# The second layer's up projection as seven block products for each pair of chunks

## The diff under test

In the second layer two chunks (two steps) become one period. For two chunks of the inner width, two halves of the inputs and two halves of the round's tokens (256 each), the up projection is a 2 x 2 by 2 x 2 block product. It is done with seven block products in place of eight, in the Winograd form of Strassen's scheme. Four sums of weight blocks are made for each pair of chunks, by VectorE, and rounded by ScalarE with the remainders taken by GpSimd; four sums of input blocks are made once a round. TensorE does seven products, each of two input chunks in three terms on 256 columns, into halves of four PSUM banks. ScalarE copies the first product, and VectorE joins the products from PSUM into the four blocks of the result. Relu and square then read SBUF. The down products of a pair run in the period after it. VectorE now also takes the remainders of the down weights in the second layer (GpSimd before), and ScalarE rounds the square (VectorE before, through the gate, which has no effect in the second layer). The loop over the groups of a round is unrolled by rounds. The output goes through one staging tile of its own, which also holds the input sums. The first pair's sums and casts are made in the last round of the first layer.

Of the diff, allocation, semaphores, the preparation in the first layer and the last copies are left out.

```diff
+        HT = CT // 2
+        PAIRS = FC // 2
+        A11, A12, A22, S1, S2, S3, S4 = range(7)
+        T1, T3, T2, T4 = range(4)
+        SUM_ORDER = (T2, T1, T3, T4)
+        wp_hi = (sb("wp_hi", [P, 7 * HT], F32R), win_parts)
+        wp_lo = [sb(f"wp_lo{j}", [P, 7 * HT], F32R) for j in range(2)]
+        t_hi = sb("t_hi", [P, 4, CT], F32R)
+        t_lo = sb("t_lo", [P, 4, CT], F32R)
+        w_sums = sb("w_sums", [P, 4 * HT])[:]
+        C11, C12, C21, C22, U2, U4, U3, M1 = range(8)
+        h_sums = sb("h_sums", [P, 8, HT])
+        staged = sb("staged", [P, KC, CT])
...
+        PRODUCTS = ((A11, (0, 0), ps_b[:, 0:HT]), (A12, (1, 0), ps_h[:, 0, 0:HT]), (S2, T2, ps_h[:, 0, HT:]),
+                    (S1, T1, ps_h[:, 1, 0:HT]), (S3, T3, ps_h[:, 1, HT:]), (S4, (1, 1), ps_s[:, 0:HT]),
+                    (A22, T4, ps_s[:, HT:]))
...
+        def rounds_left(eng, step, period):
+            for g in range(1, NG):
+                group(step, L2 - 1, g)
+            for u in range(L2, NROUNDS):
+                peeled = NG if u == NROUNDS - 1 else NG - 1
+                for q in range(2):
+                    period(u, 0, q)
+                with eng.Fori(1, peeled) as g:
+                    for q in range(2):
+                        period(u, g, q)
+                for g in range(peeled, NG):
+                    for q in range(2):
+                        period(u, g, q)
...
+        def x_block(x, u, half, late):
+            first = tokens_of(u)[0] + late * HT
+            return x[:].rearrange("p (k n) -> p k n", n=T)[:, 2 * half:2 * half + 2, first:first + HT]
...
+            def products(u, t, slot, first):
+                for i, (w, x, bank) in enumerate(PRODUCTS):
+                    ready = 3 * t + (1 if w <= A12 else 3 if w == A22 else 2)
+                    pe.wait_ge(wp_hi_done, ready)
+                    pe.wait_ge(wp_lo_done, ready)
+                    if not isinstance(x, tuple) and first:
+                        made = 4 * (u - L2) + SUM_ORDER.index(x) + 1
+                        pe.wait_ge(t_hi_done, made)
+                        pe.wait_ge(t_lo_done, made)
+                    if isinstance(t, int) and t == 0:
+                        pe.wait_ge(relu_done, STEPS * L2)
+                    elif i == 0:
+                        pe.wait_ge(m1_copied, t)
+                    else:
+                        pe.wait_ge(combined, 4 * t - (3 if i < 3 else 0 if i < 5 else 1))
+                    for k in range(2):
+                        if isinstance(x, tuple):
+                            x_hi_part, x_lo_part = x_block(x_hi, u, *x)[:, k], x_block(x_lo, u, *x)[:, k]
+                        else:
+                            x_hi_part, x_lo_part = (t_[:, x, k * HT:(k + 1) * HT] for t_ in (t_hi, t_lo))
+                        columns = slice(w * HT + k * P, w * HT + (k + 1) * P)
+                        nc.tensor.matmul(bank, wp_hi[slot][:, columns], x_hi_part, start=(k == 0), stop=False)
+                        nc.tensor.matmul(bank, wp_lo[slot][:, columns], x_hi_part, start=False, stop=False)
+                        last = nc.tensor.matmul(bank, wp_hi[slot][:, columns], x_lo_part, start=False, stop=(k == 1))
+                    last.then_inc(m_done, 1)
+            def period(u, g, q):
+                s = STEPS * u + 4 * g + 2 * q
+                products(u, pair_of(u, g, q), q, is_first(g) and q == 0)
+                for c in ((1,) if is_opening(u, g, q) else (0, 1)):
+                    begins = is_first(g) and q == 1 and c == 0
+                    down_hi(s - 2 + c, c, CT, bank_read_of(u) if begins else None)
+                    down_lo(s - 2 + c, c, CT, is_first(g) and q == 0 and c == 1)
+            rounds_left(pe, step, period)
             last_step = NROUNDS * STEPS - 1
+            down_hi(last_step - 1, 2, CT)
+            down_lo(last_step - 1, 2, CT, False)
...
+            def cast_sum(u, x):
+                nc.scalar.copy(t_hi[:, x], staged[:, x]).then_inc(t_hi_done, 1)
+            def cast_first_row(f, slot):
+                nc.scalar.copy(part(wp_hi[slot], A11, A12), raw_weights(f)[:, 0:CT]).then_inc(wp_hi_done, 1)
+            def cast_sums(t, slot):
+                act.wait_ge(w_sums_done, 4 * t + 4)
+                nc.scalar.copy(part(wp_hi[slot], S1, S4), w_sums).then_inc(wp_hi_done, 1)
+            def cast_last(f, slot):
+                nc.scalar.copy(part(wp_hi[slot], A22), raw_weights(f + 1)[:, HT:CT]).then_inc(wp_hi_done, 1)
...
+            def split_wout_hi(s, c, f):
+                act.wait_ge(down_done, KC * (s - 1))
+                nc.scalar.copy(wout_hi[:, c], raw_weights(f + c)[:, CT:]).then_inc(wout_hi_done, 1)
+            def split_g_hi(s, c):
+                act.wait_ge(square_done, s + 1)
+                act.wait_ge(down_done, KC * (s - 1))
+                nc.scalar.copy(g_hi[:, c], square[:, c]).then_inc(g_hi_done, 1)
...
+            def squares(s, c):
+                wait(act, square_done, s)
+                nc.scalar.activation(relu[:], h_sums[:, 2 * c:2 * c + 2].rearrange("p a n -> p (a n)"), ACT.Relu
+                                     ).then_inc(relu_done, 1)
+                act.wait_ge(relu_done, s + 1)
+                act.wait_ge(g_lo_done, s - 1)
+                nc.scalar.activation(square[:, c], relu[:], ACT.Square).then_inc(square_done, 1)
+            def period(u, g, q):
+                s = STEPS * u + 4 * g + 2 * q
+                t = pair_of(u, g, q)
+                before = ahead_of(g, q, -1)
+                after = ahead_of(g, q, 1)
+                opening = is_opening(u, g, q)
+                if u > L2 and is_first(g) and q == 0:
+                    act.wait_ge(t_sums_done, 2 * KC * (u - L2 + 1))
+                    act.wait_ge(m_done, 7 * t)
+                    for x in SUM_ORDER:
+                        cast_sum(u, x)
+                if not opening:
+                    split_wout_hi(s - 2, 0, before)
+                    split_g_hi(s - 1, 1)
+                    split_wout_hi(s - 1, 1, before)
+                if is_first(g) and q == 1:
+                    for k in range(KC):
+                        if u == L2:
+                            split_y_hi(u, s - 1, k)
+                        elif k % 2 == 0:
+                            act.wait_ge(down_done, KC * (s - 3) + k + 1)
+                            nc.scalar.copy(staged[:, k], ps_y[:, k]).then_inc(y_copied[0], 1)
+                act.wait_ge(m_done, 7 * t + 1)
+                wait(act, combined, 4 * t - 3)
+                nc.scalar.copy(h_sums[:, M1], PRODUCTS[0][2]).then_inc(m1_copied, 1)
+                wait_weights(act, u, g, q, 1)
+                if opening:
+                    act.wait_ge(h_ready, STEPS * L2)
+                cast_first_row(after, 1 - q)
+                cast_sums(t + 1, 1 - q)
+                cast_last(after, 1 - q)
+                act.wait_ge(combined, 4 * t + 3)
+                squares(s, 0)
+                act.wait_ge(combined, 4 * t + 4)
+                squares(s + 1, 1)
+                split_g_hi(s, 0)
...
+            X_BLOCKS = ((0, 0), (0, 1), (1, 1), (1, 0))
+            B11, B12, B22, B21 = range(4)
+            def gather(u, b):
+                block_of = staged[:, b].rearrange("p (k n) -> p k n", n=HT)
+                nc.vector.tensor_tensor(block_of, x_block(x_hi, u, *X_BLOCKS[b]), x_block(x_lo, u, *X_BLOCKS[b]), ALU.add
+                                        ).then_inc(t_sums_done, 1)
+            def sum_x(u, x):
+                base = 2 * KC * (u - L2) + KC
+                into, a, b, made = {T1: (B11, B12, B11, 0), T3: (B12, B22, B12, 1), T2: (B22, B22, T1, 2),
+                                    T4: (B21, B21, T2, 3)}[x]
+                dve.wait_ge(t_sums_done, base + made)
+                nc.vector.tensor_tensor(staged[:, into], staged[:, a], staged[:, b], ALU.subtract
+                                        ).then_inc(t_sums_done, 1)
+            def split_sum_lo(u, x):
+                dve.wait_ge(t_hi_done, 4 * (u - L2) + SUM_ORDER.index(x) + 1)
+                nc.vector.tensor_tensor(t_lo[:, x], staged[:, x], t_hi[:, x], ALU.subtract).then_inc(t_lo_done, 1)
+            def sum_weights(t, f, sums):
+                first, second = (w_raw[:, bass.ds(f + c, 1), 0:CT].rearrange("p o n -> p (o n)") for c in range(2))
+                s1, s2, s3, s4 = (part(w_sums, n) for n in range(4))
+                for n in sums:
+                    if n == 0:
+                        made = nc.vector.tensor_tensor(s1, part(second, 0), part(second, 1), ALU.add)
+                    elif n == 1:
+                        made = nc.vector.tensor_tensor(s3, part(first, 0), part(second, 0), ALU.subtract)
+                    elif n == 2:
+                        dve.wait_ge(w_sums_done, 4 * t + 1)
+                        made = nc.vector.tensor_tensor(s2, s1, part(first, 0), ALU.subtract)
+                    else:
+                        dve.wait_ge(w_sums_done, 4 * t + 3)
```

(207 more changed lines are left out.)

24 lines of the change are left out of this document (11 added, 13 removed).

## The computation

```python
a = softmax(scale * q @ k.T + bias, masked)       # B, H, S, D = 2, 8, 768, 64
x = (a @ v) laid out as tokens x (heads * D)      # 1536 x 512
h = x @ w_in;   x2 = (s * max(h, 0)**2 + b) @ w_out    # w_in 512 x 2048, w_out 2048 x 512
h = x2 @ w2_in; out = (max(h, 0)**2) @ w2_out
```

## Where the time went without the edit

| what | value |
|---|---|
| time, median of 3 runs | 630.7 us (630.55 to 630.87) |
| the profiled execution's own time | 630.53 us |
| its span | 628.7 us |
| TensorE busy | 622.0 us (99%) |
| VectorE, ScalarE, GpSimd busy | 307.7, 311.1, 306.5 us (49% each) |
| TensorE in the chain that ended last | 96% of the span |
| granted TensorE clock, mean | 0.999 |

### One profiled run, no edit

How to read it: one execution, slowest core, us unless ns; L and a number is a source line. 1 busy time by engine, 2 the same in 40 slices (tenths; PEclk the granted TensorE clock), 3 DMA queues, 4 the chain that set the end, 5 groups by cost and what they waited for, 6 DMA issues and landing times.

```text
span 628.7 us, 10327 instructions
## 1 busy us (share of the span) xinstructions
PE 622.0 (99%) x3085; PEld 521.2 (83%) x3085; DVE 307.7 (49%) x747; ACT 311.1 (49%) x564; POOL 306.5 (49%) x251
## 2 busy tenths in 40 slices
PE   8999999999999999999999999999999999999997
PEld 6888888888888888877888888888888888888886
DVE  8768766655877666553333342233433322333333
ACT  5665555554655555553444454444544444544443
POOL 7236555554565555634444444444444444444442
PEclk9999999999999999999999999999999999999999
DMA  7878443222222221012332300000010000100001
GB/s 179 217 239 256 139 135 101 76 75 80 73 68 69 67 67 43 1 34 102 100 100 100 102 4 1 0 0 0 4 65 1 0 0 0 67 0 0 0 0 67
DMA packets 20035, 41.38 MB, mean 66 GB/s; under 512 B 3040, under 2 KB 9312, under 8 KB 20000
## 3 DMA queue, kind: packets, MB, share of 16 engines
q1 hardware_dynamic: 19424, 40.75, 21.9%
q10 hardware_dynamic: 576, 0.20, 0.2%
HBM read 37.80 MB, written 3.15 MB: 65 GB/s over the span
## 4 chain that ended last, share of the span: by engine, by line
PE 96%; DVE 2%; issue 1%; ACT 0%; POOL 0%; DVEq 0%; ACTq 0%; POOLq 0%
PE ps_y L549 14%; PE ps_h L516 14%; PE ps_y L541 14%; PE ps_y L543 14%; PE ps_h L521 14%; PE ps_h L526 14%; PE ps_b L490 4%; PE ps_b L474 2%; PE ps_y L490 1%; PE ps_s L465 1%; PE ps_s L463 1%; PE ps_h L501 1%; PE ps_s L449 1%; DVE work L910 1%; PE ps_y L556 1%
## 5 line engine op out<-in xcount | busy, mean ns | idle before, releaser
L1224 POOL TENSOR_TENSOR wout_lo<-w_raw,wout_hi 128x512 fp32r<-128x512 f32 x96 | 124.9, 1301 | 190.6 <-ACT wout_hi L827 190.6
L1129 DVE TENSOR_SCALAR g_hi<-square,gate 128x512 fp32r<-128x512 f32 x96 | 68.9, 718 | 281.1 <-ACT square L861 281.1
L541 PE MATMUL ps_y<-g_hi,wout_hi 128*128 128x512 f32 x384 | 150.2, 391 | 0.0
L543 PE MATMUL ps_y<-g_hi,wout_lo 128*128 128x512 f32 x384 | 149.6, 390 | 0.0
L1218 POOL TENSOR_TENSOR win_lo<-w_raw,win_hi 128x512 fp32r<-128x512 f32 x96 | 125.2, 1304 | 18.2 <-ACT win_hi L741 13.5
L855 ACT ACTIVATE relu<-ps_h 128x512 f32<-128x512 f32 x96 | 57.5, 599 | 117.7 <-PE ps_h L526 116.6
L827 ACT CAST wout_hi<-w_raw 128x512 fp32r (+1 forms) x96 | 59.7, 621 | 109.4 <-PE ps_y L549 106.5
L549 PE MATMUL ps_y<-g_lo,wout_hi 128*128 128x512 f32 x384 | 106.4, 398 | 0.9 <-DVE g_lo L1136 0.9
L516 PE MATMUL ps_h<-x_hi,win_hi 128*128 128x512 f32 (+1 forms) x380 | 104.9, 398 | 0.0
L521 PE MATMUL ps_h<-x_lo,win_hi 128*128 128x512 f32 (+1 forms) x380 | 102.0, 390 | 0.0
L526 PE MATMUL ps_h<-x_hi,win_lo 128*128 128x512 f32 (+1 forms) x380 | 101.9, 390 | 0.0
(11 more groups left out here) (107 smaller groups left out, 483.3 us busy)
## 6 DMA issues: line engine op xcount, KB each, us to landing
w_raw<-w_in SPq DMA_DIRECT2D x32, 512.0 KB, 3.6
qk_raw<-qk_in SPq DMA_DIRECT2D x67, 192.0 KB, 3.3
values<-v_in SPq DMA_DIRECT2D x40, 132.0 KB, 2.1
out<-tables SPq DMA_DIRECT2D x8, 256.0 KB, 2.6
out<-work SPq DMA_DIRECT2D x4, 256.0 KB, 2.1
w_raw<-qk_in SPq DMA_DIRECT2D x4, 192.0 KB, 4.6
qk_raw<-qk_in SPq DMA_DIRECT2D x4, 128.0 KB, 3.6
w_raw<-qk_in SPq DMA_DIRECT2D x4, 128.0 KB, 3.1
```

The lines of the kernel that those rows point to most:

```text
L541: nc.tensor.matmul(ps_y[:, k, 0:n], wout_hi[:, j % 2, k * P:(k + 1) * P], g, start=bank_read is not None, stop=False)
L543: nc.tensor.matmul(ps_y[:, k, 0:n], wout_lo[:, j % 2, k * P:(k + 1) * P], g, start=False, stop=False)
L1129: nc.vector.tensor_scalar(g_hi[:, j % 2, 0:size], squares, s_gate, b_gate, ALU.mult, ALU.add).then_inc(g_hi_done, 1)
L1224: nc.gpsimd.tensor_tensor(wout_lo[:, j % 2], raw[:, CT:], wout_hi[:, j % 2], ALU.subtract).then_inc(wout_lo_done, 1)
```

## Measured

Faster: a run takes 1.4% less time than it did.

| what | before | after |
|---|---|---|
| time, median | 630.73 us | 622.00 us (621.86 to 622.24) |
| ratio, 95% interval | | 0.986 (0.985 to 0.988) |
| span of the profiled execution | 628.7 us | 620.4 us |

What follows compares the result with a forecast made beforehand. TensorE was taken to bound the second layer: 0.50 us saved a pair, 12.1 us over 24 pairs, less 1.5 us for edges, from 630.73 us gave a forecast of 620 us, range 615 to 627.

Steps and rivals of the forecast that it cites:

- The step that TensorE bounds the end: Second layer: TensorE is busy throughout, so whatever leaves its stream shortens the end one for one if other engines keep up.
- The step that the other engines have room: Second layer, per pair: VectorE 6.6 us, ScalarE 7.6, GpSimd 4.5, all under the new period of 10.33 us.
- the edges: Starts of rounds: input sums with extra casts and remainders just ahead of the products using them, estimated to cost 1.5 us.
- the rival of 1 us of waiting a pair: Second layer: the longer four-engine chain with single buffers misses the period, giving about 643 us; chance of slower 0.09.
- The sum: Second layer: 12.1 us saved on up products over 24 pairs, with 1.5 us for the edges, giving 620 us.
- The pace of a half-size product: Second layer's up products: 0.117 us per 256-column product, so 4.91 us a pair in place of 5.42.
- The reading of that pace: Up products: columns fall by one eighth, but each half-size product pays its own fixed cost, giving 0.117 us each.
- The down products were taken as unchanged: Second layer: the change leaves the 24 down products of a pair alone, with no change in their time.

## Looking back

### Why the prediction came out right, and why the gain was 2 us smaller

**The main cause.** The kernel became faster because TensorE, which has no room in the second layer, does seven block products in place of eight. With an eighth block product of the same kind put back and all else kept, the changed kernel took 637.5 us, slower than the 630.6 us of the kernel before and 15.5 us above the 622.0 us of the change. So everything else in the change costs about 7 us, and the missing product pays for it twice over.

**The step that TensorE bounds the end held.** The prediction took it that whatever leaves TensorE's stream shortens the end one for one. The up products of a pair of chunks fell from 5.44 us to 4.94 or 4.99 us. Over the second layer TensorE's stream became 8.45 us shorter, all losses counted, and the profiled span 8.3 us.

**The step that the other engines have room held, except at the edges.** VectorE's load was put at 6.6 us a pair; inside a round it is 6.8 us (27.25 us busy in the four pairs from 463.77 to 505.57), and with the input sums and copies at a round's ends it is 7.6 us (73.1 us busy in 100, times 10.45). ScalarE's was put at 7.6 us and is 7.0 us, GpSimd's at 4.5 and is 4.4. In the middle of a round TensorE waits for none of them, and the rival of 1 us of waiting a pair did not come. At four places it does wait, for something that VectorE makes late: twice at the start of a round, once where the second layer begins, and once at the last pair.

**The sum was 2 us too good.** It foresaw 12.1 us off the up products and 1.5 us lost at the edges, 10.6 us in all. TensorE's starts give 11.4 us off the up products. Of that, 1.4 us are lost in the holes at the starts of the two later rounds, 0.4 us in the two other waits for VectorE, and 1.1 us in slower down products, which had no term. That leaves 8.45 us.

- *The pace of a half-size product* was taken from four products in the attention, 0.117 us. Over 42 in a row it is 0.1182 us. The full product was put at 0.2257 us, 100 us over the 443 products of a window, which counts those at its two ends whole; it costs 0.2267 us. Together that makes 0.7 us of the difference.
- *The reading of that pace* as columns and a fixed cost was incomplete. With the up products of the kernel before cut into halves a product took 0.120 us, and cut into quarters 0.1106 us, which sent the kernel to 764.7 us; in the attention products of 66 columns follow each other 0.11 us apart too, but for the first gap of a group. Half of 0.2267 us is 0.1133 us, so at 256 columns the time for columns and the floor of a product nearly meet, and the real pace lies above both. The Trainium skill, in "TensorE: Matmul & The Clock Gate", section "LDWEIGHTS (loading the stationary operand)", puts the load of weights at the number of their columns over 1.2 in nanoseconds, an estimate of 107 ns for 128. The floor of 0.1106 us measured here is near that. That the load and not the issue of the two instructions sets it is argued, not shown, and the trace's own record of a load lasts 0.19 us behind 512, 256 and 128 columns alike.
- *The edges* were put at 1.5 us with no working shown, so it is luck that the holes at the starts of rounds take 1.4 us. They come from VectorE making the next round's four input sums late. With those sums made one period earlier the holes closed, and the kernel took 620.8 us. Two edges were not foreseen, for 0.4 us: where the second layer begins TensorE waits until VectorE has read the first layer's last output out of PSUM, and at the last pair it waits for VectorE's remainder of the down weights. These two are read from the trace alone.
- *The down products were taken as unchanged*, and that step failed, for 1.1 us. Behind a run of short products the first twelve take 2.76 us in place of 2.72. It is so in the kernel before as well when its up products are cut: 2.75 us behind halves and 2.83 us behind quarters, with nothing new on the other engines. By what means stays open. Short products are not the only thing that does it: in the kernel before, uncut, the twelve down products below follow only products of 512 columns and still take 2.75 us (369.17 to 371.92).

```profile
369.17 0.39 PE L541 MATMUL ps_y<-g_hi,wout_hi 128*128 128x512 f32 x1
...
371.92 1.07 PE L516 MATMUL ps_h<-x_hi,win_hi 128*128 128x512 f32 x4
```

### What to carry to other kernels

A scheme that saves arithmetic by cutting blocks in half is paid from the columns that TensorE no longer streams, and each product keeps a floor. Here an eighth of the up columns was worth 16.3 us at the old price and brought half of that. At 256 columns there was hardly any reserve left, and at 128 columns the same work cost 134 us more. A second level that halves the columns again would need 73.5 products a pair; at 0.1106 us that is an estimate of 8.1 us in place of 4.97, so it would lose. Before such a change, take the pace of the short product from starts in a trace, over as long a row of them as there is, and look at what lies ahead of each new round's first use of a sum.

### What the hardware showed that was not expected

- A product of fp32r operands with its own weight load took 0.2267 us at 512 columns, 0.1176 to 0.120 us at 256 and 0.1106 us at 128, at a granted clock of 1.00 (the upper level, 2.4 GHz) in all the stretches that these are read from. From 256 to 128 columns almost nothing is gained.
- Products of 512 columns that follow a run of short ones start slower and recover: twelve took 2.72 us behind their like (2.75 us in one place), 2.75 to 2.76 us behind 256 columns, and 2.83 us behind 128.
- With the up products of the kernel before cut into quarters, TensorE stopped once for 1.3 us; 2.2 us after it had begun again the granted clock fell to the lower level (1.2 GHz) for 6.8 us, and 512-column products started 0.427 us apart there. With halves, behind a stop of 1.1 us in the same step, the granted clock stayed at 1.00.
